# Attention into a mixture of experts: the last early tile is spread differently over the seam between the two stages

## The edit

The first-layer chunks of the eighth early tile that stood in the last attention step and group are moved behind attention; every later chunk moves back accordingly, and its last second-layer chunk stands after the gate products, right before the expert tiles. In the last attention group, TensorE turns group k-1 back earlier and multiplies the first two tiles by the values ahead of the last transposition, and ScalarE takes the second transposed tile ahead of the last exponential. ScalarE also does the first ReLU of the early tile and the exponential of the logits at other places.

```diff
--- before.py
+++ after.py
@@ -299,7 +299,6 @@
             table = {}
             for n, part in enumerate(parts):
                 table.setdefault(at[n * len(at) // len(parts)], []).append(part)
-            table.setdefault((STEPS - 2, SLOTS - 1), []).append(("lead", LAST))
             return table
 
         early_at = early_parts()
@@ -545,11 +544,6 @@
             def early_part(c, t):
                 if c == "turn":
                     early_turn_rows(0)
-                elif c == "lead":
-                    pe.wait_ge(ew_in[t % 2], 32 * (t // 2 + 1))
-                    pe.wait_ge(exT_done, t + 1)
-                    pe.wait_ge(ey_done, t)
-                    early_first(t, 0, 6, range(0, 2))
                 elif c == 0:
                     pe.wait_ge(ew_in[t % 2], 32 * (t // 2 + 1))
                     pe.wait_ge(exT_done, t + 1)
@@ -611,17 +605,19 @@
 
             r, k = UNITS // 2 - 1, GROUPS - 1
             values(r, k - 1)
-            early_first(LAST, 0, 6, range(2, DC))
             turn(r, GROUP * k)
+            turn_back(r, k - 1)
             pe.wait_ge(evac, BIAS + TILES)
             turn(r, GROUP * k + 1, 0, 2)
-            turn_back(r, k - 1)
+            values(r, k, range(GROUP - 1))
             turn(r, GROUP * k + 2, 2, 2)
-            values(r, k, range(GROUP - 1))
             values(r, k, range(GROUP - 1, GROUP))
             turn_back(r, k)
 
-            early_first(LAST, 1, 4, range(0, 3))
+            pe.wait_ge(ew_in[LAST % 2], 32 * (LAST // 2 + 1))
+            pe.wait_ge(exT_done, LAST + 1)
+            pe.wait_ge(ey_done, LAST)
+            early_first(LAST, 0, 6, range(0, 3))
 
             pe.wait_ge(code_ready, 2)
             for b in range(2, B):
@@ -631,10 +627,8 @@
                 mm = code_rows(b, 2, TPU)
             mm.then_inc(code_ps, 1)
 
-            early_first(LAST, 1, 4, range(3, DC))
-            early_turn_h(LAST, 0)
-            pe.wait_ge(ehT_done, 2 * LAST + 1)
-            early_second(LAST, range(0, 1))
+            early_first(LAST, 0, 6, range(3, DC))
+            early_first(LAST, 1, 4, range(0, 3))
 
             cnt = s_sb[:, 3 * S - 1:3 * S]
             pe.wait_ge(counted, 1)
@@ -646,7 +640,8 @@
             pe.matmul(ps[:, 5, 0:1], e_before, ntile[:, 0:1], start=True, stop=False)
             pe.matmul(ps[:, 5, 0:1], b_before, cnt, start=False, stop=True).then_inc(counts_ps, 1)
 
-            early_turn_h(LAST, 1)
+            early_first(LAST, 1, 4, range(3, DC))
+            early_turn_h(LAST, 0)
 
             pe.wait_ge(place_ready, 1)
             place = ps[:, 1, 0:COLS * GW].rearrange("p (c e) -> p c e", e=GW)
@@ -660,7 +655,8 @@
             pe.wait_ge(tcmp_ready, 1)
             pe.matmul(ps[0:1, 3, 0:32], notlast, tcmp[:, :], start=True, stop=True).then_inc(table_ps, 1)
 
-            early_second(LAST, range(1, 4))
+            pe.wait_ge(ehT_done, 2 * LAST + 1)
+            early_second(LAST, range(0, 3))
 
             pe.wait_ge(low_ready, 1)
             pe.wait_ge(high_ready, 1)
@@ -671,8 +667,10 @@
                                stop=c == COLS - 1)
             mm.then_inc(rows_ps, 1)
 
+            early_turn_h(LAST, 1)
+            early_second(LAST, range(3, 4))
             pe.wait_ge(ehT_done, 2 * LAST + 2)
-            early_second(LAST, range(4, FC)).then_inc(ey_ps, 1)
+            early_second(LAST, range(4, FC - 1))
 
             def turn_rows(t, q, par):
 
@@ -736,6 +734,7 @@
                 mm = pe.matmul(ps[:, 7, 0:3 * NTA], lane_of[:, c, :], gate_marks[:, c, :], start=c == 0,
                                stop=c == COLS - 1)
             mm.then_inc(gates_ps, 1)
+            early_second(LAST, range(FC - 1, FC)).then_inc(ey_ps, 1)
             pe.wait_ge(table_done, 1)
             pe.wait_ge(w_first, 32)
             pe.sem_inc(w_in, 32)
@@ -911,23 +910,23 @@
             for j in range(GROUP - 1):
                 exponentiate(r, GROUP * k + j)
             take_pT(r, GROUP * k)
+            take_pT(r, GROUP * k + 1, 0)
             exponentiate(r, GROUP * k + 2)
-            take_pT(r, GROUP * k + 1, 0)
             normalise(r, k - 1)
             take_pT(r, GROUP * k + 2)
             take_oT(r, k)
-            early_part(0, LAST)
             normalise(r, k)
 
 
             act.wait_ge(carry_ps, 1)
             act.activation(s_sb[2 * 32:P, S:2 * S], ps[2 * 32:P, 0:2, :].rearrange("p b n -> p (b n)")[:, 0:S],
                            ACT.Copy).then_inc(carry_done, 1)
+            exp_logits(slice(TPU, COLS), 2)
+            early_part(0, LAST)
             act.wait_ge(eh_ps, 2 * LAST + 2)
             act.activation(h_sb[:, 512:F], ps[:, 4, :], ACT.Relu).then_inc(eh_done, 1)
             act.wait_ge(ehT_ps, 2 * LAST + 1)
             act.activation(hT_sb[:, 0:4, :].rearrange("p f q -> p (f q)"), ps[:, 7, :], ACT.Copy).then_inc(ehT_done, 1)
-            exp_logits(slice(TPU, COLS), 2)
             early_part(2, LAST)
             early_part(3, LAST)
```

## The program it belongs to

```python
scores = scale * np.matmul(q, k.transpose(0, 1, 3, 2))
kth = np.partition(scores, -top_k, axis=-1)[..., -top_k:-top_k + 1]
scores = np.where(scores >= kth, scores, -1000000000.0)
...
attn = np.exp(scores)
attn = attn / (np.sum(attn, axis=-1, keepdims=True) + 1e-09)
x = np.matmul(attn, v)            # then (B, S, H * D)
...
for b in range(B):
    for s in range(S):
        fresh_e = int(np.argmax(logits[b, s]))
        if s == 0 or local_gate[b, s] < 0.5:
            e = fresh_e
        else:
            e = prev_e if prev_e >= 0 else fresh_e
        prev_e = e
        ...
        h = np.maximum(x[b, s] @ w1[e], 0.0)
        out[b, s] = p[e] * (h @ w2[e])
```

## Baseline

| | |
|---|---|
| time, median of 3 (lowest to highest) | 995.75 us (995.33 to 998.7) |
| the profiled execution: its own time, and its span | 995.75 us, 993.9 us |
| TensorE busy | 790.1 us (79%) |
| VectorE busy | 761.8 us (77%) |
| ScalarE busy | 510.2 us (51%) |
| GpSimd busy | 334.0 us (34%) |

### Its profile

How to read it: one execution, slowest core, us unless ns; L and a number is a source line. 1 busy time by engine, 2 the same in 40 slices (tenths; PEclk the granted TensorE clock), 3 DMA queues, 4 the chain that set the end, 5 groups by cost and what they waited for, 6 DMA issues and landing times.

```text
span 993.9 us, 16220 instructions
## 1 busy us (share of the span) xinstructions
PE 790.1 (79%) x3938; PEld 454.3 (46%) x3939; DVE 761.8 (77%) x1620; ACT 510.2 (51%) x1057; POOL 334.0 (34%) x561
## 2 busy tenths in 40 slices
PE   3766667676577686658889889888878999999996
PEld 1444344444354454435555555555454444444442
DVE  7999999999999999999999999999954101111110
ACT  3576566576666666447777667777740111111111
POOL 1244344244334334334544444544422111111101
PEclk7677776767857666677999999999999999999999
DMA  3180101000010104010245146154235154545500
GB/s 124 69 356 0 51 1 50 15 36 17 33 49 0 49 0 145 1 50 21 86 168 226 57 185 238 46 228 187 92 113 212 42 203 191 203 188 191 209 23 28
DMA packets 17642, 103.98 MB, mean 105 GB/s; under 512 B 2654, under 2 KB 5214, under 8 KB 13472
## 3 DMA queue, kind: packets, MB, share of 16 engines
q1 hardware_dynamic: 11424, 58.33, 15.7%
q10 hardware_dynamic: 2304, 33.56, 8.6%
q0 software_dynamic: 3840, 11.28, 3.3%
HBM read 93.72 MB, written 10.75 MB: 105 GB/s over the span
## 4 chain that ended last, share of the span: by engine, by line
DVE 40%; PE 29%; issue 24%; DMA 3%; ACT 2%; DVEq 2%; POOL 0%; ACTq 0%; POOLq 0%; SPq 0%
DVE top L1006 21%; DVE work L1014 14%; PE ps L701 10%; PE ps L706 10%; DMA w_sb<-in_w 2%; PE ps L541 1%; PE ps L533 1%; DVEq L202 1%; PE ps L422 1%; PE ps L690 1%; PE ps L412 1%; PE ps L451 1%; DVE rinv L977 1%; DVE top L1029 1%; DVE work L1033 1%
## 5 line engine op out<-in xcount | busy, mean ns | idle before, releaser
L1006 DVE MAX8 top<-work 128x8 f32<-128x576 f32 x423 | 304.6, 836 | 0.2 <-DVE gates L1104 0.2
L422 PE MATMUL ps<-id_sb,p_sb 128*128 128x128 f32 x720 | 137.3, 335 | 167.7 <-ACT p_sb L790 167.7
L1014 DVE MATCH_REPLACE8 work<-top,work 128x576 f32<-128x576 f32 x282 | 215.0, 834 | 0.0
L1349 POOL TENSOR_TENSOR p_sb<-s_sb,p_sb 128x576 f32<-128x576 f32 x143 | 203.2, 1421 | 33.5 <-ACT p_sb L783 25.0
L422 PEld LDWEIGHTS ps<-id_sb,p_sb 128*128 128x128 f32 x720 | 103.7, 175 | 207.6 <-issue 207.6
L783 ACT ACTIVATE p_sb<-s_sb,edge 128x576 f32<-128x576 f32 x143 | 110.3, 773 | 117.7 <-POOL edge L1344 117.7
L1241 DVE TENSOR_SCALAR moe<-ps 128x512 f32<-128x512 f32 x30 | 20.8, 692 | 191.0 <-PE ps L701 191.0
L1344 POOL TENSOR_SCALAR edge<-top 128x1 f32<-128x1 f32 x143 | 31.4, 219 | 367.2 <-DVE top L1006 354.3
L412 PE MATMUL ps<-qk_sb 64*128 64x288 f32 (+1 forms) x640 | 135.9, 560 | 7.1 <-DMA qk_sb<-in_qk 4.1
L798 ACT ACTIVATE pT_sb<-ps 128x640 f32<-128x640 f32 x144 | 101.3, 703 | 76.8 <-PE ps L422 76.7
L451 PE MATMUL ps<-pT_sb,v_sb 128*64 128x64 f32 (+5 forms) x1152 | 121.2, 373 | 8.9 <-ACT pT_sb L798 8.9
(11 more groups left out here) (162 smaller groups left out, 784.1 us busy)
## 6 DMA issues: line engine op xcount, KB each, us to landing
w_sb<-in_w SPq DMA_DIRECT2D x16, 2048.0 KB, 10.3
w_sb<-in_w ACTq DMA_DIRECT2D x16, 2048.0 KB, 11.0
qk_sb<-in_qk SPq DMA_DIRECT2D x15, 864.0 KB, 4.5
v_sb<-in_v SPq DMA_DIRECT2D x16, 320.0 KB, 2.8
x_dram<-x_sb SPq DMA_DIRECT2D x2, 1024.0 KB, 4.9
x_dram<-x_sb SPq DMA_DIRECT2D x2, 768.0 KB, 4.6
qk_sb<-in_qk SPq DMA_DIRECT2D x2, 432.0 KB, 3.5
x_dram<-x_sb SPq DMA_DIRECT2D x2, 256.0 KB, 2.4
```

The source lines that it names most:

```text
L422: mm = pe.transpose(ps[:, bank + c // 4, (c % 4) * P:(c % 4 + 1) * P], p_at(n % GROUP)[:, c * P:(c + 1) * P], id_sb[:, :])
L1006: dve.max(top[:, par, j, rnd, :], src).then_inc(chain, 1)
L1014: dve.match_replace(work[:, j, :], top[:, par, j, rnd, :], src, NEG).then_inc(chain, 1)
L1349: pool.tensor_tensor(p_at(j)[:, 0:S], s_at((GROUP * k + j) % RING), p_at(j)[:, 0:S], ALU.subtract).then_inc(added, 1)
```

## On the chip

The edit cost 0.66% of the run time.

| | before | after |
|---|---|---|
| time, median of 7 (lowest to highest) | 996.53 us (995.33 to 998.7) | 1002.85 us (1002.11 to 1006.62) |
| ratio to before (95% interval) | | 1.0066 (1.005 to 1.0083) |
| the profiled execution: its own time, and its span | 995.75 us, 993.9 us | 1003.76 us, 1002.0 us |

The change makes the kernel slower by 0.66%, about 6.6 us (6.3 us between the medians). The profiled execution of after lies 0.9 us above its median, so its span shows a little more than the typical loss (8.1 us over the profiled execution of before).

The account below looks back on a forecast made before the run. Only the seam between attention and expert tiles changes, set by VectorE until 726.6 us. Terms 0.1 + 0.2 + 1.7 = +2.0 us on 995.75 give 997.8 us, range 995.6 to 999.8.

Parts of the forecast that it names:

- the placement products: TensorE between routing steps: one more first-layer chunk in the slot ahead overfills the 0.69 us idle gap, +0.2 us.
- ahead of the first expert tile: Seam's end: last chunk behind the gate products, then the output copy, delay the first expert tile by 1.7 us.
- frees nothing on the path: Seam until 726.6 us: VectorE sets the pace, so TensorE work leaving this stretch gains nothing; no size given.
- a fall of the clock: New idle stretch before the first expert tile drops the clock, some 1004 us; chance of over 0.5% slower 0.08.
- the first term: Last attention group: copy ahead of the last exponential and value products ahead of the last transposition, together +0.1 us.

Follow-up runs that it names:

- both repairs: The changed kernel plus four dead matmul calls, and its last second-layer chunk back ahead of the gather's transposes: 996.58 us, ratio 1.0007 to the kernel before.

## Review

### Why the prediction was wrong

The forecast was 997.8 us, from 0.1 us in the last attention group, 0.2 us at the placement products and 1.7 us ahead of the first expert tile, with at most 999.8 us. Measured were 1002.85 us beside 996.53 us before, a ratio of 1.0066.

**The main cause of the miss is the granted clock of TensorE in the last attention group.** It is worth about 3 us of the loss, and the forecast had nothing for it; about as much is the new place of the last chunk, of which 1.7 us had been foreseen. The change takes eight matmuls of 128x512 (first-layer chunks of the eighth early tile, four calls that the trace shows as four instructions at 717 us and four at 722 us) out of a stretch where TensorE otherwise waits for the softmax. From 716 to 720 us its busy time falls from 3.12 to 1.48 us, and from about 720 us the granted clock is 0.50, the level of 1.2 GHz, where it was 1.00. The value products right behind take 3.47 us instead of 1.86, a set of transpositions 1.30 instead of 0.71. Put back as dead matmuls whose result is never read, the same work makes the kernel faster: from 1.0066 to 1.0039 of before (2.7 us), and, with the last chunk also put back, from 1.0040 to 1.0007 (3.3 us), with intervals that are apart in the second pair. In the profiles, one execution for each kernel, three of three kernels without matmuls in these places show a granted clock of 0.50 to 0.78 from 720 to 724 us, and five of five with them show 1.00.

The Trainium skill states in "TensorE: Matmul & The Clock Gate", Part 1 (The HAM clock gate), that the throttled state is the default and activity releases it, with the two levels 1.2 and 2.4 GHz. By that rule a kernel can pay for work that is taken away from TensorE, and the trace agrees: 0.50 without the chunks, 1.00 with them. Ahead of the fall, between 715.2 and 720.6 us, TensorE of the changed kernel ran two sets of transpositions (0.74 us each) and nothing else.

**The step that failed** is the first one: because VectorE sets the pace there, TensorE work leaving this stretch "frees nothing on the path", and its removal was priced at nothing. That VectorE set the pace holds, up to 726.5 us before and 726.7 us after. But the chunks had a second effect, they kept the clock up for the chain that follows, where TensorE's transpositions, value products and turning back are on the path. That chain, from the end of VectorE's last attention work to the first routing step, was to grow by 0.1 us. In the profiles it grew from 6.91 to 11.79 us, and was back at 7.72 us with the dead matmuls. (The profiled dip of the changed kernel is the longest of the three seen; the timed runs give the clock 2.7 to 3.3 us.) The prediction did name a fall of the clock as the way to a slow time, for some 1004 us, but looked for it in the idle stretch ahead of the first expert tile, where the granted clock stayed at 1.00.

**The low clock and the new order of the last group work on each other.** ScalarE now copies the second transposed tile ahead of the last exponential. With the dead matmuls, at the full clock, the exponential starts 0.14 or 0.66 us behind VectorE's last step (before, 0.09 us). At the low clock the copy waits for slow transpositions, and the exponential starts 3.1 us behind. The last transposition also stands behind the value products of the first two tiles now. At the full clock that costs 0.24 us up to the first routing step (7.06 instead of 6.82 us from the exponential on); at the low clock these products take 2.40 us and the same way takes 8.69 us.

So the first term was mis-sized even without the clock. Foreseen were 0.1 us; the traces show 0.3 us (dead matmuls and the last chunk put back) and 0.8 us (dead matmuls alone). With the new order alone in the kernel before, the ratio was 1.0011 (1.0002 to 1.0021), which is 1.1 us. In its profiled execution, where TensorE came late into the group, the order cost about 1.6 us at the full clock, most of it ahead of the exponential, and the clock fell behind it. With the old order put back in the changed kernel the ratio was 1.0046, but the dip of its profiled execution was also shorter, so this gives no size for the order.

**The placement products** were to cost 0.2 us. At the full clock the stretch from the first routing step to the row index takes 16.65 to 16.67 us with the new placement of the chunks and 16.77 us before: no loss. The placement products start 0.11 us behind VectorE's last step ahead of them instead of 0.05. (The kernel before has a dip of its own in this stretch, 0.65 from 744 to 748 us, but its last row products wait 0.22 us for VectorE, so it is not on the path.) In the changed kernel it took 17.87 us, because three chunks that stand in the way of the code products took 4.48 us at the low clock; six such instructions take 2.79 us at the full clock.

**Ahead of the first expert tile** the mechanism was right and the size too small: 1.7 us foreseen, 2.45 us in the trace. The chunk (0.93 us), the copy (0.69 us) and the 0.1 us between them came out as said. What was mis-sized is the time behind the copy. It was taken as the 0.94 us that stood there before, but that number was counted from the end of the gate products, with the copy long done. Behind the copy the first expert matmul comes after 1.61 to 1.66 us in all six kernels in which it waits for it. Putting the last chunk back ahead of the gather's transposes took the ratio from 1.0066 to 1.0040, and from 1.0039 to 1.0007 in the kernel with the dead matmuls: 2.6 and 3.2 us.

**The sum closes.** With the dead matmuls, the last chunk back and the old order, the kernel takes 1.0001 (0.9991 to 1.0011) of the time before. About 3 us of the 6.6 us are the clock, about 3 us the last chunk's place, and the rest, up to about 1 us, is put down to the order of the last group: alone in the kernel before it gave 1.0011 (1.0002 to 1.0021), and taken out of the kernel with both repairs it cannot be told from noise (1.0007 to 1.0001).

### What to carry to other kernels

Before work is taken out of a stretch where TensorE is sparsely used, look at which matmuls behind that stretch are on the path: the work may be what holds the granted clock, and then it is worth more than its busy time. Read the granted clock in windows of a few microseconds around every chain of small dependent steps, in more than one execution. And when a new wait is put ahead of an engine's sequence, do not price what follows it by a gap that was measured while the wait was long satisfied; here that gap grew from 0.94 to 1.65 us.

### What the runs showed of the hardware

- Dead matmuls, eight of 128x512 at a place where TensorE waits anyway, made the kernel 2.7 us faster in one pair of kernels and 3.3 us in another, and the granted clock of the stretch behind them was 1.00 instead of 0.50.
- The length of a dip differs between executions and kernels with the same work in the stretch: about 13.7 us in the profiled execution of the changed kernel, 6.8 us in that with the last chunk put back, 3.4 us in that with the old order put back. Dips at other places of the seam come and go: 0.65 from 744 to 748 us in the kernel before, none there with the dead matmuls, 0.50 from 744 to 752 us in the kernel before with the new order, whose executions span 995.41 to 1000.16 us.
- From the end of ScalarE's copy that TensorE waits for to the first expert matmul, which reads a table value first, 1.61 to 1.66 us passed in six kernels, where 0.94 us (0.96 us in one more kernel) behind the gate products were enough when the copy was already done. What these 0.7 us consist of, no run here shows.
